# Attention stage: state and inter products one head at a time in 64-wide parts of TensorE's array, with a compact state

### What is the reference?

```python
# attention with decay, q/k/v: batch 2, heads 8, sequence 768, head_dim 64
intra = np.einsum('bhic,bhjc->bhij', qb, kb) * Dmask[None]
intra = np.einsum('bhij,bhjd->bhid', intra, vb)
inter = np.einsum('bhid,bhde->bhie', qb * lam_pow[None], kv_state)
out[:, :, sl] = intra + inter
kv_state = lam_block[None, :, None, None] * kv_state + np.einsum('bhsd,bhse->bhde', kb * rev_pow[None], vb)
...
x = out.transpose(0, 2, 1, 3).reshape(1536, 512)
h = np.maximum(x @ w_in, 0.0); x = h * h @ w_out          # 512 -> 2048 -> 512
# then a mixture of 8 experts, one per token: softmax gate, sigmoid output gate, relu^2 MLP 512 -> 1024 -> 512
```

### What was edited?

The inter product becomes eight products of one head each, 64 rows by 64 columns of the array, and the state product eight of 128 rows by 64 columns with 64 moving columns instead of 128. The state keeps only the diagonal blocks, [128, 2, 4, 64]. A head is placed by half (heads 0 to 3, heads 4 to 7) and slot in it. The result of a unit lies in two banks, the new state in one bank that all units share, and the scores of the upper half in one bank instead of two. The state's decay moves from GpSimd to ScalarE. The second query and key tile is loaded before the first key and value tile, and `lam` is loaded from ScalarE's queue.

```diff
-        kv = take("kv", [P, B, PAIRS, P])
-        kvdec = take("kvdec", [P, B, PAIRS, P])
+        kv = take("kv", [P, B, PAIRS, D])
+        kvdec = take("kvdec", [P, B, PAIRS, D])
...
+        def mixed(b):
+            return bank_pair[2 + b][:, :, 0:2 * C].rearrange("p r (g c) -> p r g c", g=2)
+        def score_bank(sl, r):
+            return 1 if r else 2 * (sl % 2)
+        STATE = 3
...
-            sp.dma_start(lam_sb[:, :], lam).then_inc(lam_in, 16)
+            load_qk(0)
             for n in range(U * B):
-                load_qk(n)
+                if n + 1 < U * B:
+                    load_qk(n + 1)
                 load_kv(n)
... (GpSimd)
-                    if past and future:
-                        pool.wait_ge(kv_ok, n - B + 1)
-                        nc.gpsimd.tensor_tensor(kvdec[:, b, :, :], kv[:, b, :, :],
-                                                qpow[:, :, C - 1].unsqueeze(2).broadcast_to([P, PAIRS, P]),
-                                                ALU.mult).then_inc(kvdec_ok, 1)
... (ScalarE)
+                    if not (first and sl < B) and not (last and sl >= B):
+                        act.wait_ge(kv_ok, n - B + 1)
+                        if first and sl == B:
+                            act.wait_ge(qpow_ok, 1)
+                        for g in range(PAIRS):
+                            ins = nc.scalar.activation(kvdec[:, b, g, :], kv[:, b, g, :], ACT.Copy,
+                                                       scale=qpow[:, g, C - 1:C])
+                        ins.then_inc(kvdec_ok, 1)
+            act.dma_start(lam_sb[:, :], lam).then_inc(lam_in, 16)
+            attend(0, True, False)
... (VectorE)
-                last.then_inc(masked, 1)
+                for r in (1, 0):
+                    nc.vector.tensor_tensor(sc[:, sl % 2, r], heads(score_bank(sl, r)), dmask[:, r * PAIRS:(r + 1) * PAIRS, :],
+                                            ALU.mult).then_inc(masked, 1)
...
-                            for r in range(2):
-                                ins = nc.vector.tensor_tensor(diag(kv[:, b], r), diag(heads(5 + 2 * b), r),
-                                                              diag(kvdec[:, b], r), ALU.add)
+                            ins = nc.vector.tensor_tensor(kv[:, b], fresh, kvdec[:, b], ALU.add)
... (TensorE)
-                if not (first and sl < 2):
-                    pe.wait_ge(masked, n - 1)
+                if not (first and sl == 0):
+                    pe.wait_ge(masked, 2 * n - 1)
...
+                    def out_cols(h):
+                        r, g = h // PAIRS, h % PAIRS
+                        return bank[4 + 2 * b + r][g % 2 * D:(g % 2 + 1) * D, g // 2 * C:(g // 2 + 1) * C]
...
                         for g in range(PAIRS):
-                            ins = nc.tensor.matmul(mix[:, g * C:(g + 1) * C], kv[:, b, g, :], qdecT[:, b, g, :],
-                                                   start=(g == 0), stop=False, skip_group_check=True)
+                            for r in range(2):
+                                rows = slice(r * D, (r + 1) * D)
+                                ins = nc.tensor.matmul(out_cols(r * PAIRS + g), kv[rows, b, g, :], qdecT[rows, b, g, :],
+                                                       start=(g < 2), stop=False, skip_group_check=True)
...
-                    for g in range(PAIRS):
-                        for r in range(2):
-                            h = 2 * g + r
-                            ins = nc.tensor.matmul(mix[r * D:(r + 1) * D, g * C:(g + 1) * C],
-                                                   kv_n[:, sl, 1, h * D:(h + 1) * D], sc[:, b, r, g, :],
+                    for h in range(H):
+                        r, g = h // PAIRS, h % PAIRS
+                        ins = nc.tensor.matmul(out_cols(h), kv_n[:, sl, 1, h * D:(h + 1) * D], sc[:, b, r, g, :],
...
+                        if not (first and sl == 0):
+                            pe.wait_ge(kv_ok, n)
                         for g in range(PAIRS):
-                            ins = nc.tensor.matmul(new[:, g * P:(g + 1) * P],
-                                                   kdec[:, b, 2 * g:2 * g + 2, :].rearrange("p h d -> p (h d)"),
-                                                   kv_n[:, sl, 1, g * P:(g + 1) * P], start=True, stop=True)
+                            for r in range(2):
+                                h = r * PAIRS + g
+                                ins = nc.tensor.matmul(bank[STATE][r * D:(r + 1) * D, g * D:(g + 1) * D], kdec[:, b, h, :],
+                                                       kv_n[:, sl, 1, h * D:(h + 1) * D], start=True, stop=True)
```

More of the change, by code:

```diff
@@ L201, in build @@
         split_i = new("split_i", [1, NTAB], I32)
-        bank = [ctx.enter_context(nc.psum_tensor(f"bank{i}", [P, 512], F32)) for i in range(8)]
+        bank_pair = [ctx.enter_context(nc.psum_tensor(f"bank{2 * i}", [P, 2, 512], F32)) for i in range(4)]
+        bank = [bank_pair[i // 2][:, i % 2, :] for i in range(8)]
         def heads(b):
@@ L214, in build @@
         dve_step, pool_step = sem("dve_step"), sem("pool_step")
-        ident_ok, after_ok, pow_zero, consts_ok, mask_ok, qpow_ok, kv_zero = (
-            sem(s) for s in ("ident_ok", "after_ok", "pow_zero", "consts_ok", "mask_ok", "qpow_ok", "kv_zero"))
+        ident_ok, after_ok, pow_zero, consts_ok, mask_ok, qpow_ok = (
+            sem(s) for s in ("ident_ok", "after_ok", "pow_zero", "consts_ok", "mask_ok", "qpow_ok"))
         qdec_ok = sem("qdec_ok")
@@ L241, in build, with by_bank @@
         e_down, e_y = sem("e_down"), sem("e_y")
+        def mixed(b):
+            return bank_pair[2 + b][:, :, 0:2 * C].rearrange("p r (g c) -> p r g c", g=2)
+        def by_bank(a):
+            return a.rearrange("p (r g) c -> p r g c", r=2)
+        def score_bank(sl, r):
+            return 1 if r else 2 * (sl % 2)
+        STATE = 3
         def rows_copied(blk, r):
             return (y_act, y_dve)[r % 2], 2 * blk + r // 2 + 1
-        def diag(t, r):
-            return t[r * D:(r + 1) * D, :, r * D:(r + 1) * D]
         block = ctx.enter_context(nc.Block())
@@ L349, in _ @@
             nc.gpsimd.memset(pow_one[:, :, 1:C], 0.0).then_inc(pow_zero, 1)
-            nc.gpsimd.memset(kv[:, :, :, :], 0.0).then_inc(kv_zero, 1)
             link(nc.gpsimd.memset(ones[:, :], 1.0))
@@ L404, in decay @@
                                                 ALU.mult).then_inc(kdec_ok, 1)
-                    if past and future:
-                        pool.wait_ge(kv_ok, n - B + 1)
-                        nc.gpsimd.tensor_tensor(kvdec[:, b, :, :], kv[:, b, :, :],
-                                                qpow[:, :, C - 1].unsqueeze(2).broadcast_to([P, PAIRS, P]),
-                                                ALU.mult).then_inc(kvdec_ok, 1)
-            pool.wait_ge(kv_zero, 1)
             decay(0, True, False)
@@ L467, in before_last, with attend @@
                 nc.scalar.copy(wg_parts[:, :, 0, :], wg[:, :, :]).then_inc(wghi_ok, 1)
-            def attend(i, last):
+            def attend(i, first, last):
                 for sl in range(U * B):
                     n = U * B * i + sl
+                    b = sl % B
                     if last and sl == U * B - 1:
                         before_last()
-                    act.wait_ge(av_ok, n + 1)
-                    nc.scalar.copy(x[:, i, 0, :, sl * P:(sl + 1) * P], heads(4 + 2 * (sl % B))).then_inc(xhi_ok, 1)
-            with act.Fori(0, NC // U - 1) as i:
-                attend(i, False)
+                    if not (first and sl < B) and not (last and sl >= B):
[6 more added lines that the diff above has]
+                        ins.then_inc(kvdec_ok, 1)
+                    act.wait_ge(av_ok, n + 1)
+                    nc.scalar.copy(by_bank(x[:, i, 0, :, sl * P:(sl + 1) * P]), mixed(b)).then_inc(xhi_ok, 1)
+            act.dma_start(lam_sb[:, :], lam).then_inc(lam_in, 16)
+            attend(0, True, False)
+            with act.Fori(1, NC // U - 1) as i:
+                attend(i, False, False)
             def split_in(kt):
@@ L537, in mlp @@
                         split_piece(0, 2)
-            attend(NC // U - 1, True)
+            attend(NC // U - 1, False, True)
             act.wait_ge(init_out, 16)
@@ L632, in decay_powers, with mask_part @@
                 nc.vector.tensor_tensor_scan(flat(qpow), flat(pow_mul), flat(pow_one), 0.0, ALU.mult, ALU.add).then_inc(qpow_ok, 1)
-            def mask_part(n, b, free):
+            def mask_part(n, sl, free):
                 dve.wait_ge(qk_ok, n + 1)
@@ L637, in mask_part @@
                     dve.wait_ge(av_ok, n - 1)
-                for r in range(2):
-                    last = nc.vector.tensor_tensor(sc[:, b, r], heads(2 * b + r),
-                                                   dmask[:, :, :].rearrange("p (g r) c -> p r g c", r=2)[:, r],
-                                                   ALU.mult)
```

(41 more changed lines are left out.)

### What does the profiler show before the change?

How to read it: one execution, slowest core, us unless ns; L and a number is a source line. 1 busy time by engine, 2 the same in 40 slices (tenths; PEclk the granted TensorE clock), 3 DMA queues, 4 the chain that set the end, 5 groups by cost and what they waited for, 6 DMA issues and landing times.

```text
span 558.1 us, 8866 instructions
## 1 busy us (share of the span) xinstructions
PE 532.7 (95%) x2859; PEld 441.4 (79%) x2860; DVE 274.7 (49%) x417; ACT 197.8 (35%) x303; POOL 82.8 (15%) x88
## 2 busy tenths in 40 slices
PE   7999999999999999999999975999999999999994
PEld 6888888888888878888878855788888888778883
DVE  6666544443332222232222277958358567884231
ACT  1212544443322222232222282726244537761120
POOL 7972000000000000000000004022212121222000
PEclk9999999999999999999999995999999999999998
DMA  8962332330200000240004044866517474951000
GB/s 321 347 206 99 126 113 81 109 96 19 77 0 1 0 1 1 75 151 1 0 0 150 0 150 148 286 227 205 189 68 273 150 263 145 340 202 38 26 19 2
DMA packets 26059, 65.65 MB, mean 118 GB/s; under 512 B 3183, under 2 KB 3183, under 8 KB 26034
## 3 DMA queue, kind: packets, MB, share of 16 engines
q1 hardware_dynamic: 23394, 57.72, 29.5%
q0 software_dynamic: 2640, 7.61, 3.7%
HBM read 59.02 MB, written 7.34 MB: 119 GB/s over the span
## 4 chain that ended last, share of the span: by engine, by line
PE 91%; DVE 4%; issue 1%; DMA 1%; ACT 1%; SPq 0%; DVEq 0%; POOL 0%; ACTq 0%; POOLq 0%
PE bank L950 24%; PE bank L1024 23%; PE bank L1161 16%; PE bank L1148 14%; PE bank L924 4%; PE bank L986 2%; PE bank L935 2%; PE bank L975 2%; PE bank L993 2%; DMA qk_t<-in_qk_cols 1%; DVE wexp L875 1%; PE bank L1034 1%; DVE wexp L714 1%; ACT wexp L502 0%; ACT x L547 0%
## 5 line engine op out<-in xcount | busy, mean ns | idle before, releaser
L950 PE MATMUL bank<-x,win 128*128 (+1 forms) x576 | 139.2, 392 | 1.0 <-issue 1.0
L1024 PE MATMUL bank<-wout,hsplit 128*128 128x512 f32 x576 | 137.4, 389 | 0.0
L950 PEld LDWEIGHTS bank<-x,win 128*128 128x128 f32 x576 | 107.2, 188 | 23.6 <-issue 1.3
L1024 PEld LDWEIGHTS bank<-wout,hsplit 128*128 128x128 f32 x576 | 108.1, 188 | 22.5
L1161 PE MATMUL bank<-wexp,h2T 128*128 x384 | 96.1, 399 | 3.1 <-DVE h2T L880 3.1
L1148 PE MATMUL bank<-wexp,xsT 128*128 x384 | 94.2, 394 | 0.4 <-DVE xsT L880 0.4
L1161 PEld LDWEIGHTS bank<-wexp,h2T 128*128 128x128 f32 x384 | 70.0, 188 | 16.8 <-issue 3.8
L1148 PEld LDWEIGHTS bank<-wexp,xsT 128*128 128x128 f32 x384 | 70.8, 188 | 14.5 <-issue 0.6
L729 DVE TENSOR_TENSOR hsplit<-sq_h,hsplit 128x512 fp32r<-128x512 f32 x48 | 33.2, 692 | 83.2 <-ACT hsplit L519 83.0
L724 DVE TENSOR_TENSOR sq_h<-bank,relu_h 128x512 f32<-128x512 f32 x48 | 33.2, 691 | 79.8 <-ACT relu_h L510 79.8
L419 POOL DMA_INDIRECT xs<-x_rows,slot_tok x17 | 26.8, 1579 | 296.4 <-DVE slot_tok L847 291.3
(11 more groups left out here) (147 smaller groups left out, 390.6 us busy)
## 6 DMA issues: line engine op xcount, KB each, us to landing
raw_e<-in_moe_w SPq DMA_DIRECT2D x64, 512.0 KB, 4.8
qk_t<-in_qk_cols SPq DMA_DIRECT2D x12, 512.0 KB, 6.0
kv_n<-in_kv_rows SPq DMA_DIRECT2D x12, 512.0 KB, 4.9
raw_in<-in_moe_w_in SPq DMA_DIRECT2D x16, 256.0 KB, 2.9
raw_out<-in_moe_w_out SPq DMA_DIRECT2D x16, 256.0 KB, 2.6
x_rows<-y_sb SPq DMA_DIRECT2D x12, 256.0 KB, 2.2
xs<-x_rows,slot_tok POOLq DMA_INDIRECT x17, 5.3
out<-y,slot_tok POOLq DMA_INDIRECT x16, 2.8
```

Of the source, the lines that this page charges most:

```text
L950: last = nc.tensor.matmul(bank[kt % 2][:, :], win[:, a, j, kt * P:(kt + 1) * P], x[:, blk, c, j, :], start=(j == 0 and (a, c) == THREE[0]) ...
L1024: last = nc.tensor.matmul(bank[4 + r][:, :], hsplit[:, kt % 2, a, r * P:(r + 1) * P], wout[:, c, kt, :], start=(kt == 0 and (a, c) == THRE ...
```

### How fast was the old version?

| | us |
|---|---|
| median of 3 runs | 560.31 (558.77 to 560.37) |
| the profiled execution | 559.86 |
| its span | 558.1 |
| TensorE busy | 532.7 (95%) |
| VectorE busy | 274.7 (49%) |
| ScalarE busy | 197.8 (35%) |
| GpSimd busy | 82.8 (15%) |
| mean granted clock | 0.983 of full speed |

### Did it help?

Run time went down by 1.4%.

The kernel after takes 551.55 us (median of 4 runs, 550.88 to 552.35) beside 560.29 us before: 8.7 us less, ratio 0.9856, 95% interval 0.9834 to 0.9877. The profiled execution's span fell from 558.1 to 549.4 us.

What follows compares the result with a forecast made beforehand. TensorE was taken to bound attention, and all that follows. From 560.3 us: less 4.5 (inter), 3 (state) and 1 (start), plus 1 given back, gives 552.8, said as 553.0 us, range 548.5 to 557.5.

Steps and rivals of the forecast that it cites:

- Inter product: Attention units: with all four quarters running together its 16 instructions take about 0.55 us instead of 1.09; 9 x 0.5 = 4.5 us.
- way to slower: Inter and state products: quarters do not run together, 16 separate instructions at 1.3 us each, new waits 1 us; about 565 us.
- State product: Attention units: moving columns halve, weight loads stay; between 1.02 and 0.55 us, taken as 0.8, times 10 units: 3 us.
- Start: Head of attention: second query tile precedes first value tile and `lam` leaves that queue; 1 us gained, offset by new waits.
- new waits: Attention: about 1 us given back to the single state bank, the shared score bank and loads that must follow faster.
- free move of `lam`: Start of the kernel: the `lam` load leaves the loading queue, within the 1 us gain, with no cost of its own counted.
- The loads did follow: Attention loads: they must now follow faster, part of the about 1 us given back.
- What comes after attention: Stages after attention: all TensorE-bound, moving forward unchanged.

### Why was the prediction right?

The forecast was 553.0 us, between 548.5 and 557.5; measured 551.55.

**The main cause.** Through the steady part of attention TensorE is the only engine in the chain of waits, and the change cuts two of the four products of each unit: inter from 1.09 to 0.60 us, state from 1.09 to 0.46. The unit of 4.29 us became 3.18, and the first MLP tile, with which the next stage begins, starts 8.57 us earlier. With the state product alone put back to 128x128 the unit was 3.80 us and the time 557.2 us; with the decay alone put back on GpSimd the time was 551.6 us, no change. So the gain is the two products', and they add up.

**The sum, redone with measured terms.** The trace has 10 inter and 10 state products; the forecast's text gives all four products to each of 12 units, but its sum counted 9 and 10. Inter: 10 units x 0.49 = 4.9 us, less 0.49 because the wait ahead of the first MLP tile grew from 0.97 to 1.46, so 4.4. State: 10 x 0.63 = 6.3 (5.6 by the time of the kernel with that product alone put back). Start: 0.52 for the later second score product and (1.44 - 1.02) + (0.85 - 0.46) + (1.86 - 1.09) = 1.58 for three products at the lower clock, so 2.1 lost. 4.4 + 6.3 - 2.1 = 8.6 us; the first MLP tile started 8.57 us earlier.

**Inter product: right in size and in reason.** The forecast took half a microsecond in 9 units, 4.5 us, on the ground that the quarters run together and that the last unit's gain goes into a wait. Measured: 4.4. The product came out at 0.60 us, not 0.55; the forecast had rounded its saving of 0.54 down to 0.5, which is what came. The wait before the first MLP tile ends 2.05 us after the values product ahead of it, and 2.06 before the change, so an earlier end of the last inter product does only lengthen it. With the same instructions confined to two quarters it took 1.07 us, so the quarters are the reason, and not the smaller tiles. The forecast's way to slower had 1.3 us for products whose quarters do not run together, a figure that no row gives: with two quarters in use the product is as long as the full-width one was (1.09), and a single quarter at a time was not run.

**State product: the term was mis-sized.** The forecast took 0.8 us, half way between loads that go one after another (1.02) and loads of both halves together (0.55), and 3 us in all. Measured 0.46 and 6.3 us, below even the lower of the two: 16 loads that alternate between the halves pass in 0.60 us. With the products issued half by half instead of alternating, the loads took 0.88 and the product 0.74. The values product was a poor model: it has as many loads of the same shape, 0.85 us for 16, and also alternates between the halves, but has twice the moving columns. So the 0.85 was not the pace of the loads.

**Start: a term put at nothing.** The forecast took about 1 us gained, because the second query tile is loaded earlier, and about 1 us given back to new waits, and let `lam` leave the loading queue for free. With `lam` alone put back first on that queue, the first two came as forecast: the second score product started at 7.50 us instead of 8.48 before, 0.98 gained, and the second state product later stood idle for 1.19 us until the one state bank was free. What failed is the free move of `lam`. Issued at the same 0.82 us from ScalarE's queue, beside the large loads, `lam` landed after 3.7 us instead of 1.7. The mask, which needs it, came 2 us later. The second score product, which through the shared score bank waits for the first masking, left TensorE idle for 2.0 us, and the granted clock then fell to 0.50. With `lam` alone put back the time was 549.45 us and the clock stayed at 1.00: the move cost 2.1 us. In the kernel after, the wait for the single state bank is hidden behind the slow products; where the clock held it showed, as 1.19 us with `lam` first and 0.17 us with the small products in another order.

**The range held, the middle was hit by luck.** The state was worth 3.3 us more than forecast, the start 2.1 us less; the total was off by 1.45 us. Without the move of `lam` the kernel takes 549.45 us, 3.55 below the forecast and still in its range.

**The rest.** The loads did follow: between 16 and 40 us they moved 327 GB/s, where the kernel before moved 285 in the same stretch, and TensorE was busy all of it. What comes after attention moved forward unchanged, as forecast (503.5 us before, 503.4 after).

### What carries over to other kernels?

Here small products that use different parts of the array ran side by side: split by head over four quarters, a product of 64 rows and 64 columns took 0.60 us where the full-width form took 1.09. Let neighbours alternate between the parts: with runs of four in one column half the state product took 0.28 us more than its 0.46, though the inter product over four quarters did not mind its order. Before moving a small load to another queue, look for who needs it: here a 6 KB table that gates the first mask cost 2.1 us when it came late, and the query tile of 512 KB that came early won 0.98. An idle TensorE may pay twice, in the wait and in the clock after it. Before sharing a bank, look for the product that must now wait until the bank has been read. When a product is taken as the model for another, check that both its weight loads and its moving columns match.

### What did the runs show of the hardware?

Overlap reaches past a neighbour. With the four quarters, two products in a row on the same quarter, and four on the same row half, cost next to nothing (0.62 us against 0.60). With two column halves, runs of two took 0.51, runs of four 0.74, alternation 0.46. The Trainium skill, in "TensorEngine Tiling (Array Packing)", section "Key Properties", says that tiles work independently and can load weights and multiply in parallel. These runs agree, with those numbers.

A pause goes with some changes of shape, but not with all. The weight loads of the 128-column state product began 0.17 us late behind the values product of 64 columns, in each unit before:

```profile
35.26 0.97 PEld L993 LDWEIGHTS bank<-kv_n,kdec 128*128 128x128 f32 x8 [0.17 <-issue]
```

The state product of the same shape as the values product has no such pause, and with the 128-column form put back the pause is there again (0.17 us). The values product behind the 64x64 inter product has one of 0.17 us. The Trainium skill, in "TensorEngine Tiling (Array Packing)", section "Key Properties", says that a change of tiling mode drains TensorE; these rows agree for the changes named so far. No pause shows from the 128x128 inter product to the values product before, nor between the score products (64 rows, 128 columns) and their neighbours.

The clock did not fall each time. It fell to 0.50 in the profiles of the kernel after, of the one with the full state product, of the one with the decay on GpSimd and of the one with the inter product in two quarters, where TensorE had idled 2.04, 2.73, 2.52 and 2.35 us. With the order of the products changed it idled 1.96 us at the same place and the clock stayed at 1.00:

```profile
10.20:11.60 1.40, 1.40 (x31) 1.40 (x30) 1.40 (x3) 0.45 (x1) 0.82 (x1) 1.00 1.03 421
```

The timed runs may show the same, though only one execution of each kernel has a trace: 550.88 to 552.35 us for the kernel after and 552.66 to 555.17 with the order changed, where the profiled execution is the fastest, but 549.41 to 549.71 us with `lam` first. The kernel with the full state product does not fit: its clock fell, and its runs lie within 0.22 us. What decides was not settled. Nor was it separated whether `lam` came late through ScalarE's queue as such or through the large loads issued at the same moment.
